# Expert steps: splitting GpSimd's gathers into two halves and moving them between the stores

## The edit

`gather` keeps the waits, the index copies and loses the issues. The eight quarter gathers become two calls of four (`gather_half`), the two stores two calls (`scatter_half`). A step now waits for all four `htl` pieces of its own step, gathers the first half's quarters, stores the first half, gathers the second half's quarters and the gates, and stores the second half.

```diff
-                for g in range(W // Q):
-                    half, n = g // QUARTERS, g % QUARTERS
+
+            def gather_half(r, half):
+                for n in range(QUARTERS):
                     pool.indirect_dma_start(
-                        out=xq[:, r, g, :], out_offset=None, in_=x_quarters,
+                        out=xq[:, r, QUARTERS * half + n, :], out_offset=None, in_=x_quarters,
                         in_offset=bass.IndirectOffsetOnAxis(ap=idx_q[:, r, n, half:half + 1], axis=0)).then_inc(
                             quarters_in[r], 16)
-                bring_meta(r)
-
-            def scatter(t, r):
-                for half in range(2):
-                    n = 2 * r + half
...
+            def scatter_half(t, r, half):
+                n = 2 * r + half
+                pool.wait_ge(rows_ready, 1)
+                pool.wait_ge(y_ready[half], t + 1)
...
             def step(t, r, s, more):
                 if more:
+                    pool.wait_ge(htl_ready, 4 * t + 4)
                     gather(t + 2, r)
-                scatter(t, r)
+                    gather_half(r, 0)
+                scatter_half(t, r, 0)
                 if more:
-
+                    gather_half(r, 1)
+                    bring_meta(r)
+                scatter_half(t, r, 1)
+                if more:
                     pool.wait_ge(quarters_in[r], 16 * (W // Q) * (s + 1))
                     pool.wait_ge(meta_in[r], 32 * (s + 2))
```

More of the change, by code:

```diff
@@ L749, in gather @@
                 pool.wait_ge(idx_copied, t)
-                for g in range(W // Q):
-                    half, n = g // QUARTERS, g % QUARTERS
+            def gather_half(r, half):
+                for n in range(QUARTERS):
                     pool.indirect_dma_start(
-                        out=xq[:, r, g, :], out_offset=None, in_=x_quarters,
+                        out=xq[:, r, QUARTERS * half + n, :], out_offset=None, in_=x_quarters,
                         in_offset=bass.IndirectOffsetOnAxis(ap=idx_q[:, r, n, half:half + 1], axis=0)).then_inc(
                             quarters_in[r], 16)
-                bring_meta(r)
-            def scatter(t, r):
-                for half in range(2):
-                    n = 2 * r + half
[L761 to L766, removed]
+            def scatter_half(t, r, half):
+                n = 2 * r + half
+                pool.wait_ge(rows_ready, 1)
+                pool.wait_ge(y_ready[half], t + 1)
+                pool.indirect_dma_start(
+                    out=out, out_offset=bass.IndirectOffsetOnAxis(ap=tok_c[:, n:n + 1], axis=0),
+                    in_=y_out[:, half, :], in_offset=None, bounds_check=N - 1,
+                    oob_is_err=False).then_inc(y_stored[half], 16)
             def step(t, r, s, more):
                 if more:
+                    pool.wait_ge(htl_ready, 4 * t + 4)
                     gather(t + 2, r)
-                scatter(t, r)
+                    gather_half(r, 0)
[4 more added lines that the diff above has]
+                scatter_half(t, r, 1)
                 if more:
```

## What the kernel has to compute

```python
def _moe2_ref(x, modality_id, w_gate, modality_bias, w1, w2):
    logits = x @ w_gate + modality_bias[modality_id]      # N = 4608, E = 8
    e_idx = np.argmax(logits, axis=1)
    ...
    gate_w = probs[np.arange(N), e_idx]
    for e in range(E):
        mask = e_idx == e
        h = np.maximum(x[mask] @ w1[e], 0.0)               # 512 -> 1024
        out[mask] = gate_w[mask, None] * (h @ w2[e])       # 1024 -> 512
```

## Where the time went without the edit

| what | value |
|---|---|
| timed, median of 3 | 1159.28 us |
| span of the profiled execution | 1294.5 us |
| TensorE (PE) busy | 1192.0 us, 92% of the span, 11982 matmuls |
| GpSimd (POOL) busy | 555.3 us, 43% |
| mean granted TensorE clock | 0.953 |
| `xq` gathers (L752) | 152 issues, mean 955 ns |
| `out` scatters (L763) | 38 issues, mean 1014 ns |

### One profiled run, no edit

How to read it: one execution, slowest core, us unless ns; L and a number is a source line. 1 busy time by engine, 2 the same in 40 slices (tenths; PEclk the granted TensorE clock), 3 DMA queues, 4 the chain that set the end, 5 groups by cost and what they waited for, 6 DMA issues and landing times.

```text
span 1294.5 us, 29767 instructions
## 1 busy us (share of the span) xinstructions
PE 1192.0 (92%) x11982; PEld 1098.4 (85%) x11983; DVE 674.9 (52%) x1260; ACT 399.4 (31%) x906; POOL 555.3 (43%) x565
## 2 busy tenths in 40 slices
PE   9989999999999999999999978897888898878887
PEld 7879999999999999999999966677777787767776
DVE  1998988988987665344545822223222432233222
ACT  1666555556555333332323301111111311111111
POOL 2446767766774555000001064443333354433333
PEclk9999999999999999999999987889889898898898
DMA  9836536437443343443446224110111011110011
GB/s 351 298 102 183 150 111 197 131 116 208 111 139 94 103 115 114 135 143 127 134 136 225 66 74 163 41 35 32 32 34 39 24 42 39 35 32 32 32 41 41
DMA packets 103779, 137.88 MB, mean 107 GB/s; under 512 B 20083, under 2 KB 70003, under 8 KB 103668
## 3 DMA queue, kind: packets, MB, share of 16 engines
q1 hardware_dynamic: 41060, 79.51, 19.4%
q10 hardware_dynamic: 53040, 36.29, 9.6%
q0 software_dynamic: 9568, 20.51, 4.9%
HBM read 93.58 MB, written 43.21 MB: 106 GB/s over the span
## 4 chain that ended last, share of the span: by engine, by line
PE 46%; another core or an unknown queue 10%; issue 3%; DVE 1%; ACT 1%; POOL 0%; DMA 0%; ACTq 0%; POOLq 0%; DVEq 0%
PE rt L787 6%; PE rt L788 6%; PE rt L789 6%; PE x2p L787 5%; PE ab L789 5%; PE x2p L789 5%; PE x2p L788 5%; PE ab L788 5%; PE ab L787 5%; DVE htl L1980 1%; ACT hth L1406 1%; PE ab L943 0%; DMA out<-y_out,tok_c 0%; DVE gl L1545 0%
## 5 line engine op out<-in xcount | busy, mean ns | idle before, releaser
L1980 DVE SCALAR_TENSOR_TENSOR htl<-ab,hth 128x512 fp32r<-128x512 f32 x76 | 52.3, 691 | 292.2 <-ACT hth L1406 222.7
L788 PE MATMUL ab<-xtl,e1h 128*128 128x256 f32 x608 | 171.6, 282 | 4.3 <-issue 4.3
L789 PE MATMUL ab<-xth,e1l 128*128 128x256 f32 x608 | 170.2, 280 | 4.2 <-issue 4.2
L787 PE MATMUL ab<-xth,e1h 128*128 128x256 f32 x608 | 170.5, 280 | 3.0 <-issue 2.8
L1406 ACT ACTIVATE hth<-ab 128x512 fp32r<-128x512 f32 x76 | 45.3, 598 | 414.3 <-PE ab L789 229.8
L752 POOL DMA_INDIRECT xq<-x_rows,idx_q x152 | 145.1, 955 | 55.9 <-issue 42.9
L763 POOL DMA_INDIRECT out<-y_out,tok_c x38 | 38.5, 1014 | 243.6 <-DVE y_out L2001 240.0
L787 PE MATMUL x2p<-e2h,hth 128*128 128x512 f32 x152 | 70.7, 465 | 64.1 <-DVE htl L1980 59.2
L787 PEld LDWEIGHTS ab<-xth,e1h 128*128 128x128 f32 x608 | 114.8, 189 | 5.6 <-issue 4.9
L788 PEld LDWEIGHTS ab<-xtl,e1h 128*128 128x128 f32 x608 | 115.1, 189 | 5.2 <-issue 4.5
L789 PEld LDWEIGHTS ab<-xth,e1l 128*128 128x128 f32 x608 | 115.0, 189 | 3.3 <-issue 3.3
(11 more groups left out here) (236 smaller groups left out, 3528.3 us busy)
## 6 DMA issues: line engine op xcount, KB each, us to landing
gr<-g_rows SPq DMA_DIRECT2D x36, 512.0 KB, 3.5
kv<-in_v SPq DMA_DIRECT2D x24, 512.0 KB, 4.7
qt<-in_q ACTq DMA_DIRECT2D x38, 256.0 KB, 4.3
kv<-in_k SPq DMA_DIRECT2D x16, 576.0 KB, 5.3
g_rows<-gst ACTq DMA_DIRECT2D x72, 128.0 KB, 2.8
g_rows<-gst ACTq DMA_DIRECT2D x36, 256.0 KB, 3.2
x_rows<-xr SPq DMA_DIRECT2D x36, 256.0 KB, 2.2
stage<-in_moe_w SPq DMA_DIRECT2D x8, 1024.0 KB
```

Source lines behind the costliest of these rows:

```text
L787: pe.matmul(outp, lh, rh, start=first, stop=False)
L788: pe.matmul(outp, lh, rl, start=False, stop=False)
L789: return pe.matmul(outp, ll, rh, start=False, stop=last)
L1980: dve.scalar_tensor_tensor(out=htl[:, fs, :].rearrange("p f n -> p (f n)"), in0=ab[n // 2][:, n % 2, :], scalar=0.0, in1=hth[:, fs, :].rea ...
```

## Timing with the edit

New time over old: 1.0053, so slower.

The changed kernel takes 1164.53 us (median of 5 runs, 1162.95 to 1166.22) against 1159.07 us for the kernel before in the same comparison: ratio 1.0053, 95% interval [1.0041, 1.0066]. It is slower by 5.46 us.

The account below looks back on a forecast made before the run. The prediction took TensorE to set the pace in the expert steps. It added 5 us at the end less perhaps 1 us of shorter waits, +4 us on 1159.28 us, and forecast 1163.5 us, range 1138 to 1172.

Parts of the forecast that it names:

- profiling stretches the kernel: Whole span: TensorE busy 1192.0 us profiled against 1159.28 us timed, so profiling adds 135 us, into which the waits fit.
- The tail: Last step: second store behind four gathers and two gate gathers, 7.5 us, about 2.5 us hidden: +5 us.
- The first store slightly late: Last step: first half's gathers, begun 1.5 us after the first product, take about 6 us, delaying the first store slightly.
- Less perhaps 1 us of shorter waits: Shorter waits perhaps take 1 us off the +5 us, leaving +4 us.
- TensorE's 54.9 us of waits nearly absent in timed runs: Expert steps: TensorE's waits for the late fourth htl piece, 13 steps, 54.9 us profiled, taken as nearly absent when timed.
- Ten gathers hold ScalarE up: Expert steps: eight quarter and two gate gathers seem to delay ScalarE's fourth hth piece, begun 9.89 us after its third.
- Little room at a change of expert: At a change of expert, second half's gathers wait for a late y_out (1038.31), with little room before the next turn.
- The strongest other way: Expert steps: timed runs keep a third of the 54.9 us, the change removes it: minus 18 plus 5, 1146 us.

## Looking back

### Why the prediction was right, and which of its reasons was not

The forecast of 1163.5 us lies 1.03 us from the measured 1164.53 us, and its main term, a loss at the very end, is the right one. Its reason for expecting little else, that profiling stretches the kernel, was wrong.

The main cause of the measured 5.46 us is the last step. Its second store to the output, the last work of the kernel, stands in GpSimd's queue behind four quarter gathers and two gate gathers, and goes 5.65 us after its `y_out` half is ready, where the kernel before, recorded again, took 0.89 us: 4.76 us more. With the last step's gathers left out (and the wait ahead of them), and everything else as changed, the kernel took 1158.02 us, a ratio of 0.9997 [0.9988, 1.0007] to the kernel before.

- **The tail, put at 7.5 us of queue less 2.5 us hidden under the second product, +5 us: right.** From the first store to the second the changed kernel shows 1158.12 - 1149.27 = 8.85 us, of which the second product hid part: the second half was ready 1152.47 - 1149.27 = 3.2 us after the first store began. The timed loss is 5.46 us; the trace's 4.76 us lies at the lower edge of the interval (0.41% to 0.66% of 1159.07 us, 4.75 to 7.65 us).
- **The first store slightly late: no.** It went 0.96 us after its half was ready; in the kernel before, recorded again, 0.90 us.
- **Less perhaps 1 us of shorter waits: nothing.** This is the term that was mis-sized. In the kernel before, recorded again, TensorE had no wait in the expert steps, so there was none to shorten. From the first to the last of the second products' first matmuls took 404.6 us in it (742.4 to 1147.0) and 404.6 us in the changed kernel (740.8 to 1145.4). The steps neither gained nor lost.
- **TensorE's 54.9 us of waits nearly absent in timed runs: right, but not because profiling stretches the kernel.** That was the step of the reasoning that failed, and that the term was rightly left out is in part luck. The 1294.5 us belong to one odd execution and not to recording: five other recorded executions, the kernel before among them with 1159.2 us, had spans of 1157.5 to 1163.7 us. TensorE's 1192.0 us of busy time, more than the timed run, was a sound sign that this execution was not like the timed ones. Of the 131.9 us by which its span exceeds that of the changed kernel, 53.5 us are longer busy time (1192.0 less 1138.5), from matmuls at half pace behind the waits; the rest is idle time of TensorE.
- **Ten gathers hold ScalarE up: not by themselves.** In the kernel before, recorded again, they ran for 12 us beside the first product, and ScalarE's pieces kept 2.81 us. In the odd execution the tie is close, and in more than the one step that the prediction read: from 860 us on, ScalarE's fourth piece began 2.08 to 2.19 us after the record of the last gate gather ended in all 14 steps in which it came late. In the step read there, its input had been ready for about 7 us (TensorE's last `ab` matmul ended at 1011.87, the piece began at 1018.99). What tied them in that execution alone was not tried, and stays open. So does whether the change would have spared it: no execution of the changed kernel was odd.
- **Little room at a change of expert: nothing reached TensorE.** VectorE's turns waited for gathers three times after the change, 8.0 us in all, against twice and 2.3 us in the kernel before, recorded again; TensorE had no wait in either.
- **The strongest other way, 1146 us if a third of the waits were real: did not occur,** since ordinary executions have none of them.

The stores of the other steps are late as well, and cost nothing: in the step before the last, a store behind a gate gather left TensorE's pace as it was. In the changed kernel that store went at 1138.17, and the first work that waits for it, VectorE's copy of the gates in the next step, ran at 1146.17. The last store has nothing behind it but the end.

The store's record on GpSimd (1.02 us) is not its landing: the last store took 2.66 us from the start of its issue to landing in the changed kernel, and 2.62 to 2.66 us in four other recordings, but 3.69 us in the kernel before, recorded again. So that pair of traces ends only 3.7 us apart, counted from the first of the second products' matmuls, though the store is issued 4.76 us later. Beside the changed kernel without the last gathers (2.62 us) it is 4.8 us. The Trainium skill, on the page "Perfetto Trace Analysis", section "DMA Instruction — SWDGE (GPSIMD)", says that the profiler's end for such an issue marks the end of descriptor generation, and not of the data's move; the trace agrees, since VectorE's last instruction is released at 1160.87, 1.73 us after the record ends. The Trainium skill's page "DMA: Bandwidth & Descriptors", section "Anatomy of one DMA — SWDGE (gpsimd) path", gives for one DMA 2.0 us plus its bytes divided by 436e3, in us, an estimate of 2.6 us for the 256 KB of this store; the 2.62 to 2.66 us agree, the 3.69 us do not.

### What to carry to other kernels

When an engine's queue is reordered in a loop that is bound elsewhere, the inner steps may absorb it all, and the last step then shows it in full: follow the last iteration to the end by itself, and leave out prefetches that no later step uses. Here the changed kernel without the last step's gathers took 1158.02 us instead of 1164.53 us, level with the kernel before and no better, because TensorE was already busy without a gap in the steps. When a recorded span is far from the timed median, first find the stretch where the excess lies and record the kernel once more before a wait in it is counted as something to gain.

### What the runs showed that I had not expected

One execution of an unchanged kernel on one core can lose 135 us in a single stage, with TensorE waits of up to 5.2 us and granted clocks down to 0.76 over 50 us, while the same kernel recorded again has neither. Why it did is not known. The wait ahead of GpSimd's work and the split of its order each cost 5 to 7 us alone (1163.52 and 1165.01 us, against 1158.09 us), and together about the same (1164.53 us, against 1159.07 us).
